# Two q buffers, another order of loads, and twelve unread products in a fused attention and MLP kernel

**Trace summary.** How to read it: one execution, slowest core, us unless ns; L and a number is a source line. 1 busy time by engine, 2 the same in 40 slices (tenths; PEclk the granted TensorE clock), 3 DMA queues, 4 the chain that set the end, 5 groups by cost and what they waited for, 6 DMA issues and landing times.

```text
span 530.9 us, 6937 instructions
## 1 busy us (share of the span) xinstructions
PE 474.9 (89%) x2588; PEld 421.9 (79%) x2588; DVE 309.2 (58%) x576; ACT 242.8 (46%) x516; POOL 74.5 (14%) x111
## 2 busy tenths in 40 slices
PE   7487877988699999898599999898999999899996
PEld 6254744766699999686499999877789999699996
DVE  5576867898245435899335533789956333783211
ACT  3276574867133433784423333386734332541221
POOL 0000000543000000164100000044500000470000
PEclk9898998999799999998989999999999999999999
DMA  8952110000400010000300002000000000000000
GB/s 234 353 147 69 48 30 0 26 1 3 113 1 0 1 37 24 14 26 1 107 7 2 1 0 61 0 19 19 1 1 1 16 0 16 13 1 1 15 16 12
DMA packets 14320, 19.09 MB, mean 36 GB/s; under 512 B 1360, under 2 KB 12368, under 8 KB 14288
## 3 DMA queue, kind: packets, MB, share of 16 engines
q1 hardware_dynamic: 14144, 18.66, 11.7%
q10 hardware_dynamic: 144, 0.00, 0.0%
HBM read 16.43 MB, written 2.23 MB: 35 GB/s over the span
## 4 chain that ended last, share of the span: by engine, by line
PE 66%; DVE 18%; ACT 7%; issue 4%; DMA 3%; SPq 1%; POOL 1%; DVEq 0%; ACTq 0%
PE bank L1041 18%; PE bank L1043 17%; PE bank L1042 17%; PE bank L1077 3%; PE bank L1090 3%; DVE den L819 3%; DVE val L911 2%; DVE k_lo L878 2%; PE bank L1100 2%; DMA kraw<-kT 2%; PE bank L1185 2%; PE bank L1124 2%; DVE bn L901 2%; PE bank L1186 2%; PE bank L1063 1%
## 5 line engine op out<-in xcount | busy, mean ns | idle before, releaser
L1041 PE MATMUL bank<-ws_hi,vn_hi 128*128 128x384 f32 (+1 forms) x384 | 130.5, 340 | 1.6 <-POOL vn_lo L483 1.2
L1042 PE MATMUL bank<-ws_lo,vn_hi 128*128 128x384 f32 (+1 forms) x384 | 127.6, 332 | 0.0
L1043 PE MATMUL bank<-ws_hi,vn_lo 128*128 128x384 f32 (+1 forms) x384 | 127.5, 332 | 0.0
L1041 PEld LDWEIGHTS bank<-ws_hi,vn_hi 128*128 128x128 f32 x384 | 73.5, 191 | 4.3 <-POOL vn_lo L483 2.1
L1042 PEld LDWEIGHTS bank<-ws_lo,vn_hi 128*128 128x128 f32 x384 | 73.6, 192 | 1.3
L1043 PEld LDWEIGHTS bank<-ws_hi,vn_lo 128*128 128x128 f32 x384 | 73.4, 191 | 0.0
L578 ACT ACTIVATE k<-bank 128x384 f32<-128x384 f32 (+1 forms) x96 | 45.0, 468 | 46.9 <-PE bank L1043 46.6
L476 POOL TENSOR_TENSOR rstd<-mv,scalars 128x1 f32<-128x1 f32 x36 | 8.2, 226 | 394.3 <-DVE mv L905 394.3
L615 ACT ACTIVATE u<-bank 128x384 f32<-128x384 f32 (+1 forms) x48 | 22.7, 473 | 89.1 <-PE bank L1043 89.0
L1041 PE MATMUL bank<-xk_hi,wk_hi 128*128 128x384 f32 (+1 forms) x96 | 41.3, 430 | 13.9 <-DVE xk_lo L845 13.9
L935 DVE TENSOR_TENSOR gt_lo<-gt,gt_hi 128x384 fp32r<-128x384 f32 (+1 forms) x48 | 25.6, 534 | 47.2 <-ACT gt_hi L501 47.2
(11 more groups left out here) (116 smaller groups left out, 916.8 us busy)
## 6 DMA issues: line engine op xcount, KB each, us to landing
ws<-wsT SPq DMA_DIRECT2D x8, 544.0 KB, 10.8
qraw<-qT SPq DMA_DIRECT2D x16, 192.0 KB, 3.4
vraw<-vx SPq DMA_DIRECT2D x4, 520.0 KB, 5.2
kraw<-kT SPq DMA_DIRECT2D x3, 544.0 KB, 4.5
outT<-ob SPq DMA_DIRECT2D x8, 192.0 KB, 1.9
qraw<-qT SPq DMA_DIRECT2D x8, 160.0 KB, 3.2
outT<-ob SPq DMA_DIRECT2D x4, 160.0 KB, 1.8
raw_both<-wsT SPq DMA_DIRECT2D x2, 272.0 KB, 16.1
```

What stands on the lines that cost most here:

```text
L1041: mm(dst, w[0], x[0], start=start, stop=False)
L1042: mm(dst, w[0], x[1], start=False, stop=False)
L1043: return mm(dst, w[1], x[0], start=False, stop=stop)
```

**Old kernel.**

- median of 3 runs: 536.72 us (532.74 to 537.07)
- the profiled execution: 533.05 us, span 530.9 us
- TensorE busy: 474.9 us, 89% of the span
- VectorE busy: 309.2 us, 58%
- ScalarE busy: 242.8 us, 46%
- GpSimd busy: 74.5 us, 14%
- chain that ended last: TensorE 66%, VectorE 18%, ScalarE 7%, issue 4%, DMA 3%
- DMA: 19.09 MB in 14320 packets, 12368 of them from 512 B to under 2 KB

**Computes.**

```python
# 1. linear attention, per head, r = 8
phi(x) = outer(S1 @ x, S2 @ x)            # 64 features
kv  = phi(k)^T v;  z = sum_s phi(k)
x   = (phi(q) kv) / (phi(q) z + 1e-6)
# 2. channel mix with a token shift
xk = mu_k * x + (1 - mu_k) * x_prev;  xr likewise with mu_r
y  = sigmoid(xr @ w_r) * (relu(xk @ w_k)**2 @ w_v)      # 128 -> 1024 -> 128
# 3. spatial gating
h   = relu(y @ w_in);  u, v = halves of h               # 512 + 512
v_n = (v - mean) / sqrt(var + 1e-6)
out = (u * (w_spatial @ v_n + b_spatial)) @ w_out       # w_spatial 1088 x 1088
```

**Change tried.** There are two q buffers with a semaphore each, and a q load waits for the features of the group before the last rather than the last. The queue of SyncE has another order: the first weights are w_k, w_in, w_out and the first tile of the spatial weights, `s12` goes to ScalarE's queue, v and two weights are laid out by the host so that a partition reads one piece, `load_q(i, 2)` is issued a pass earlier, and the stores of groups 0 and 1 stand ahead of it. In batch 0 ScalarE makes all squares, where it made every second. The splits of w_in and w_out and of the first spatial tile stand in the lead. Both den copies come before both numerator copies there. Behind the first attention TensorE makes twelve float32 products into bank `O` that nothing reads.

```diff
--- before.py
+++ after.py
@@ -64,7 +64,7 @@
 
 
 
-FIRST_SQUARES = "AD" * (UPS // 2)
+FIRST_SQUARES = "A" * UPS
 SQUARES = "".join("B" if at in (2, 4, 5, 6) else "S" for at in range(UPS))
 
 
@@ -86,12 +86,12 @@
 
 
 
-FIRST_HI = {0: "win", 1: "wout", 2: ("ws", 0), 4: ("ws", 1), 6: ("ws", 2), 8: ("ws", 3), 10: ("ws", 4),
-            12: ("ws", 5), 14: ("ws", 6), 16: ("ws", 7), 18: "both", 19: "bias", 20: "wv"}
-FIRST_LO = {0: "ones", 1: "win", 2: "wout", 3: ("ws", 0), 5: ("ws", 1), 7: ("ws", 2), 9: ("ws", 3), 11: ("ws", 4),
-            13: ("ws", 5), 15: ("ws", 6), 17: ("ws", 7), 19: "both", 20: "bias", 21: "wv"}
-
-WARM = 8
+FIRST_HI = {1: ("ws", 1), 4: ("ws", 2), 6: ("ws", 3), 7: ("ws", 4), 10: ("ws", 5), 13: ("ws", 6),
+            15: ("ws", 7), 18: "both", 19: "bias", 21: "wv"}
+FIRST_LO = {0: "ones", 1: ("ws", 0), 2: ("ws", 1), 5: ("ws", 2), 6: ("ws", 3), 7: ("ws", 4), 10: ("ws", 5),
+            14: ("ws", 6), 15: ("ws", 7), 18: "both", 20: "bias", 22: "wv"}
+
+WARM, WARM_MIX = 8, 12
 HEAD = 2
 HEAD_LAG = 4
 HEAD_END = NT + HEAD_LAG - 2
@@ -315,7 +315,7 @@
                  put(f"xk1_{n}_lo", [P, GMAX], F32R, at=u_at + 4 * GMAX * (2 * n + 1))) for n in range(2)]
     kab = [put(f"kab{g}", [P, 2, 3, H * R], F32) for g in range(NG)]
 
-    qraw = put("qraw", [P, PAIRS, GMAX], F32)
+    qraws = [put(f"qraw{n}", [P, PAIRS, GMAX], F32) for n in range(2)]
     qf = put("qf", [P, GMAX], F32)
     xT = put("xT", [P, 1 + GMAX], F32)
     den = put("den", [P, GMAX], F32)
@@ -338,7 +338,7 @@
     KV_COL = (0, P)
 
     sem_names = """w_q w_k w_v w_r w_in w_out w_s w_sp0 w_sp1 w_sp2 w_sp3 w_sp4 w_sp5 w_sp6 w_sp7 w_sp8 w_b w_mu
-        k_first0 k_first1 k_first2 k_in v_in q_in ob_free
+        k_first0 k_first1 k_first2 k_in v_in q_in0 q_in1 ob_free
         a_full a_drained kv_full nd_full down_used s_full out_used
         wk_hi_set wk_lo_set win_hi_set win_lo_set wout_hi_set wout_lo_set wv_hi_set wv_lo_set
         wsp_hi wsp_lo both_hi both_lo bias_hi bias_lo
@@ -402,18 +402,17 @@
             load_v(b)
 
         def load_v(b):
-            sp.dma_start(vraw[:, 0:FULL, :], vx[b, 0:FULL * P, :].rearrange("(t p) c -> p t c", p=P)) \
-              .then_inc(sm["v_in"], 16)
-            sp.dma_start(vraw[0:HALFT, FULL, :], vx[b, FULL * P:S, :]).then_inc(sm["v_in"], 16)
+            sp.dma_start(vraw[:, :, :], vx[b]).then_inc(sm["v_in"], 16)
 
         def load_q(b, g):
 
             t0, n = tok(g)
-            wait(sp, sm["qf_set"], PAIRS * (b * NG + g))
+            G = b * NG + g
+            wait(sp, sm["qf_set"], PAIRS * (G - 1))
             for half in range(2):
-                sp.dma_start(qraw[64 * half:64 * half + 64, :, 0:n],
+                sp.dma_start(qraws[G % 2][64 * half:64 * half + 64, :, 0:n],
                              qT[b, :, t0:t0 + n].rearrange("(c r) t -> r c t", c=PAIRS)) \
-                  .then_inc(sm["q_in"], 16)
+                  .then_inc(sm[f"q_in{G % 2}"], 16)
 
         def store(i, g):
 
@@ -421,19 +420,18 @@
             wait(sp, sm["ob_set"], i * NG + g + 1 - NG)
             sp.dma_start(outT[i - 1, :, t0:t0 + n], ob[:, 0:n]).then_inc(sm["ob_free"], 16)
 
-        sp.dma_start(s_small[:, :], s12).then_inc(sm["w_s"], 16)
         for g in range(NG):
             t0, n = tok(g)
             sp.dma_start(kraw[:, t0:t0 + n], kT[0, :, t0:t0 + n]).then_inc(sm[f"k_first{g}"], 16)
         load_q(0, 0)
         load_v(0)
         sp.dma_start(raw_wk[:, :], w_k).then_inc(sm["w_k"], 16)
+        sp.dma_start(raw_win[:, :], w_in).then_inc(sm["w_in"], 16)
+        sp.dma_start(raw_wout[:, :, :], w_out).then_inc(sm["w_out"], 16)
+        sp.dma_start(raw_ws[0][:, :], wsT[0:P, :]).then_inc(sm["w_sp0"], 16)
+        sp.dma_start(raw_wv[:, :, :], w_v).then_inc(sm["w_v"], 16)
         sp.dma_start(wr[:, :], w_r).then_inc(sm["w_r"], 16)
-        sp.dma_start(raw_wv[:, :, :], w_v.rearrange("(j p) n -> p j n", p=P)).then_inc(sm["w_v"], 16)
-        sp.dma_start(raw_win[:, :], w_in).then_inc(sm["w_in"], 16)
-        sp.dma_start(raw_wout[:, :, :], w_out.rearrange("(j p) n -> p j n", p=P)).then_inc(sm["w_out"], 16)
-        for s in range(2):
-            sp.dma_start(raw_ws[s][:, :], wsT[P * s:P * s + P, :]).then_inc(sm[f"w_sp{s}"], 16)
+        sp.dma_start(raw_ws[1][:, :], wsT[P:2 * P, :]).then_inc(sm["w_sp1"], 16)
         load_q(0, 1)
         for s in range(2, FULL):
             sp.dma_start(raw_ws[s][:, :], wsT[P * s:P * s + P, :]).then_inc(sm[f"w_sp{s}"], 16)
@@ -444,15 +442,19 @@
 
         def body(i, kind):
             chain, spatial, lead = KINDS[kind]
-            load_q(i, 2)
             if lead:
                 load_q(i + 1, 0)
                 load_kv(i + 1)
                 load_q(i + 1, 1)
             if spatial:
-                for g in range(NG):
-                    store(i, g)
-
+                store(i, 0)
+                store(i, 1)
+            if lead:
+                load_q(i + 1, 2)
+            if spatial:
+                store(i, 2)
+
+        load_q(0, 2)
         body(0, "first")
         for i in range(1, B - 1):
             body(i, "full")
@@ -500,6 +502,7 @@
         def copy(dst, src):
             return sc.activation(dst, src, ACT.Copy)
 
+        act.dma_start(s_small[:, :], s12).then_inc(sm["w_s"], 16)
         act.dma_start(mu[:, :], x_mu).then_inc(sm["w_mu"], 16)
         act.sem_inc(sm["ob_free"], 16)
 
@@ -555,16 +558,23 @@
                 wait(act, sm["nd_full"], PAIRS * G + p - overlap(kind))
                 copy(pair_place(kind, p)[1][:, 0:n], pb[:, 0:n]).then_inc(sm["a_drained"], 1)
 
-            def q_out(G, n, p):
+            def den_copy(G, n, p):
 
                 act.wait_ge(sm["nd_full"], PAIRS * G + p + 1)
                 if p == 0:
+                    wait(act, sm["x_set"], G)
+                sc.activation(den[64 * p:64 * p + 64, 0:n], pair_place(kind, p)[0][64:128, 0:n], ACT.Copy, bias=1e-6) \
+                  .then_inc(sm["den_out"], 1)
+
+            def num_copy(G, n, p):
+
+                if p == 0:
                     act.wait_ge(sm["x_prev"], G + 1)
-                    wait(act, sm["x_set"], G)
-                from_bank = pair_place(kind, p)[0]
-                sc.activation(den[64 * p:64 * p + 64, 0:n], from_bank[64:128, 0:n], ACT.Copy, bias=1e-6) \
-                  .then_inc(sm["den_out"], 1)
-                copy(xT[64 * p:64 * p + 64, 1:1 + n], from_bank[0:64, 0:n]).then_inc(sm["nd_out"], 1)
+                copy(xT[64 * p:64 * p + 64, 1:1 + n], pair_place(kind, p)[0][0:64, 0:n]).then_inc(sm["nd_out"], 1)
+
+            def q_out(G, n, p):
+                den_copy(G, n, p)
+                num_copy(G, n, p)
 
             def mix_hi(G, n, g):
                 act.wait_ge(sm["mix_b"], 2 * G + 1)
@@ -645,8 +655,13 @@
                 q_b(0, n, -1, 0)
                 q_b(0, n, -1, 1)
                 weight_hi(wk[0][:, :], raw_wk[:, :], "w_k", 16, "wk_hi_set")
-                q_out(0, n, 0)
-                q_out(0, n, 1)
+                split_hi("win")
+                split_hi("wout")
+                for p in range(PAIRS):
+                    den_copy(0, n, p)
+                for p in range(PAIRS):
+                    num_copy(0, n, p)
+                split_hi(("ws", 0))
                 mix_hi(0, n, 0)
                 return
             if kind == "last":
@@ -943,10 +958,12 @@
                 q_features(n, -1, 1)
                 weight_lo(wk[1][:, :], raw_wk[:, :], wk[0][:, :], "wk_hi_set", 1, "wk_lo_set")
                 kv_mask()
+                split_lo("win")
                 divide(0, n, 0)
                 divide(0, n, 1)
                 mix_k(0, n, 0)
                 mix_lo(0, n, 0)
+                split_lo("wout")
                 return
             if kind == "last":
                 square(-1)
@@ -1067,7 +1084,7 @@
             def k_values(g):
 
                 if g == 0:
-                    pe.wait_ge(sm["v_in"], 32 * (kb + 1))
+                    pe.wait_ge(sm["v_in"], 16 * (kb + 1))
                     wait(pe, sm["nd_out"], kb * NG * PAIRS)
                 pe.wait_ge(sm["kp_set"], kb * NG + g + 1)
                 features = kp_first[g] if kind == "lead" else kp
@@ -1082,11 +1099,11 @@
             def q_expand(G, n, g, p):
 
                 if p == 0:
-                    pe.wait_ge(sm["q_in"], 32 * (G + 1))
+                    pe.wait_ge(sm[f"q_in{G % 2}"], 32 * (G // 2 + 1))
                     if lead and g == NG - 1:
                         pe.wait_ge(sm["kv_f_set"], kb + 1)
                 wait(pe, sm["nd_out"], PAIRS * G + p - overlap(kind))
-                a = pair_place(kind, p)[0]
+                a, qraw = pair_place(kind, p)[0], qraws[G % 2]
                 mm(a[:, 0:n], sq[0:64, 0, :], qraw[0:64, p, 0:n], start=True, stop=True)
                 pb = bank(("b", g, p))
                 mm(pb[:, 0:n], sq[64:128, 1, :], qraw[64:128, p, 0:n], start=True, stop=True) \
@@ -1212,6 +1229,8 @@
                     k_values(g)
                 attend(0, n, -1, 0)
```

(9 more changed lines are left out.)

**Forecast.** After the first batch TensorE was taken to bound the kernel, stalling twice for the next batch's k. Gains of 15.5 + 1.5 + 2 + 4 = 23 us, less 1 to 2 us, gave 515 us, range 506 to 525.

**Effect.** Change in run time: -4.9%.

The changed kernel took 514.04 us as the median of 4 runs (506.05 to 517.06), the kernel before 535.84 us (532.74 to 537.07). The ratio is 0.9513, with a 95% interval of 0.9386 to 0.9639. The profiled execution took 512.53 us with a span of 510.6 us. The kernel before had 533.05 and 530.9 us there.

The account below looks back on a forecast made before the run.

Parts of the forecast that it names:

- The main cause: Next batch's k load waits behind a q load for the single q buffer; two buffers issue it some 10 us sooner.
- Its size: TensorE's two waits for k and the low clock behind each: 2 x (5.9 + 1.9), about 15.5 us gained.
- the low clock: After each k stall TensorE runs at granted clock 0.72 over 6.8 us, losing about 1.9 us more each time.
- The squares and the splits: First batch: TensorE waits 9.8 us for VectorE's squares; ScalarE making them and two splits moved to the lead give 4 us.
- The twelve products: Unread products before the first up product keep the clock full instead of 0.66 over 25 to 30 us, worth 2 us.
- The products' price: About 0.48 us each, together 5.7 us, inside TensorE's 6.49 us wait before the first up product at 23.31.
- The lead: TensorE waits for v before 10.11; longer pieces and one issue less ahead give 1 us, den copied first 0.5 us.
- The discount for a next limit: Taken off the summed gain of 23 us: 1 to 2 us for what becomes the next limit.
- The bad case: k lands late behind another queue wait; products at half clock delay first up 5 us; ScalarE limits first batch; 542 us.

**Why the prediction was right, and which of its terms were not.**

**The main cause: k stood behind a q load.** The forecast said that the k load of the next batch waits in SyncE's queue behind a q load for the single q buffer, that a second buffer lets it start some 10 us sooner, and that this is most of the gain. With the second q buffer and its wait alone, the kernel took 521.0 us beside 537.68 us, ratio 0.9658. With everything of the change kept and only the old wait put back, it took 529.83 us instead of 514.04 us, and two waits for k of 13.0 us in all returned. So this one wait is worth about 16 us of the 22 by the medians, and 18 of some 26 us by the ratios, and the queue's new order and the longer pieces of v are not what brings it. The mechanism was read off the program and two rows: the k load was issued at 132.61, although the low part by GpSimd that its own buffer waits for had started at 118.02 and ended at 119.31. In the run with the second buffer alone the load followed the end of that low part by 0.09 us. The Trainium skill's page "DMA: Bandwidth & Descriptors", section "Anatomy of one DMA — SWDGE (gpsimd) path", says that a semaphore wait happens on the issuing sequencer before dispatch, never in the DMA engines. The trace agrees: the loads behind the waiting q load were not issued until it was (q to 132.5, k at 132.61, v at 133.18).

**Its size was a little low, by the clock.** The forecast had 5.9 us of wait and 1.9 us of low clock for each pass, 15.5 us in all. Both passes lasted 128.3 and 128.8 us before, and 120.1 and 119.4 us with the second buffer alone, so 8.2 and 9.4 us less, 17.6 in all. Of that, TensorE's idle time gave 5.8 and 5.4 us, as forecast. Its busy time for the same products fell by 2.4 and 4.0 us, where the forecast had 1.9 twice. The term that was too small is the low clock. The forecast took the 0.72 over 6.8 us behind the first wait for both, but behind the second wait the trace of the kernel before has

```profile
265.30:272.00 6.70, 6.70 (x26) 6.70 (x27) 2.92 (x5) 0.33 (x1) 0.00 (x0) 0.59 0.08 22
```

which by the same reckoning is 2.7 us, and the clock was also low before that wait, 0.87 over 240 to 253 us. In the changed kernel's own profiled execution the pass of batch 1 gained only 5.9 us, because the clock was low at 80 to 90 us and at 110 to 115 us there. Another execution of it took 119.7 us for that pass.

**The squares and the splits: right together, not shown apart.** The forecast had 4 us for the first pass from both. The pass of batch 0 went from 65.4 us to 59.9 and 59.0 us in two executions of the changed kernel, and TensorE's idle time in it from 13.2 us to 8.9 and 7.5. With the splits back in the pass it was 61.4 us, at the same granted clock and with 10.6 us idle, so the splits are worth about 2 us in these single executions. With every second square on VectorE again it was 63.8 us, but TensorE was busy 4.9 us longer there at a low granted clock (0.87 against 0.95) and idle 1.0 us less, so that run doesn't price the squares. They are the likely part of the rest, since the kernel before waited 9.8 us for squares by VectorE and the changed one 1.9 us for those by ScalarE, but that is argued. In the whole time neither edit can be told from the changed kernel.

**The twelve products: the step that failed.** The forecast took the low clock at 25 to 30 us to be worth 2 us once the products fill TensorE's wait. They fill it, and the granted clock is 1.00 from 20 to 60 us. But without them the pass of batch 0 took 58.8 us at a granted clock of 0.57 up to 30 us, against 59.9 and 59.0 us with them. The wrong step was to count the clock of one window as time won for the pass. With the products the clock was low later, at 60 to 70 us and from 80 us, and without them it stayed at 1.00 from 30 us to the end of the pass. Over the whole pass the granted clock was 0.95 and 0.94 with them and 0.96 without, and TensorE was busy 51.0 and 51.6 us with them and 50.0 without. So in these executions the products did not remove low clock, it came elsewhere. Why it came there is open, and as the kernel before has low clock in that pass without the products (0.71 at 40 to 45 us), one execution without any isn't a rule. The pass also hides some clock: with the second buffer alone TensorE was busy 1.0 us longer in it than in the kernel before (53.2 against 52.2), and it took 65.4 us in both. The whole times (ratios 0.9495 without and 0.9497 with the products, intervals of about 0.5% and 0.9% to each side) can't exclude 2 us, so this rests on the stages of single executions.

**The products' price: right by luck.** The forecast had 0.48 us for each product and 5.7 us for twelve, and they took 6.22 us. It read the 36 records of 65 columns in 4.37 us as 36 products, but the program makes 18 products there (9 tiles, 2 pairs of heads), with two records each, as the twelve leave 24. Read so, the same scaling by columns gives 0.96 us each and 11.5 us. The wider products cost less for a column than that (0.26 us for a record of 256 columns, 0.12 us for one of 65), and the two errors cancelled.

**The lead: 1.5 us expected, none found between the two profiles.** v did come sooner, and the k-v products start at 9.65 instead of 10.11. But in the changed kernel's profiled execution the two attention products ran at a granted clock of 0.66 from 15 to 20 us and ended at 17.22. The reciprocals began at 17.77 against 17.75, and the first up product at 23.34 against 23.31. Copying both den halves first had no room to show, since the second half is read from the bank of the second, later product. Where the old lead had a like clock (0.68 from 15 to 20 us, with the second buffer alone) it was 24.2 us long, against 23.3 and 23.2 us of two new leads at 0.66, so about 0.9 us may be there under the clock. Six leads in the new order ran from 23.2 to 29.6 us, so this isn't shown.

**The sum.** 15.5 + 1.5 + 2 + 4 was 23 us less 1 to 2, against 21.8 us by the medians and some 26 us by the ratio. That the median came out within 1 us of the forecast is partly luck: two terms were too small (17.6 and 5.5 to 6.4 us, where the forecast had 15.5 and 4) and two showed nothing, and the executions of the changed kernel spread over 11 us. The discount for a next limit has no counterpart: apart from k, TensorE's waits behind 82 us are those of before. The bad case, k late behind another wait of the queue and products at half clock that delay the first up product, did not occur. The products ended at 23.23, 0.1 us before the first up product, but its input was ready only at 23.19, as it was at 23.17 before, so they delayed nothing.

**What to carry to other kernels.**

Where one queue issues loads for several buffers in program order, compare the issue time of a late load with the time at which its own buffer came free. A gap between the two is the wait of the load ahead of it, and one more buffer for that load takes it away (another place in the queue might too; no run here tried that alone). What it gives is not the gap but the stall of the engine that wants the load: here the gap was 13.3 us and the stall 5.9 us. Price a stall of TensorE with the busy stretch at low clock behind it too, and look at the clock of the whole stage, not of one window, before a change in it is counted as time. Where a product leaves several records, count products in the program before pricing one. When executions of one program differ by 2%, compare stretches between two fixed events rather than spans, and split each into busy and idle time, so that a change in clock isn't taken for the effect of an edit.

**What the runs showed of the hardware.**

The lead of the same program differs from one execution to the next by the clock. In the changed kernel it was 23.3 and 29.6 us long, and the same 36 records of k-v products took 4.37 and 8.13 us. In three variants of it, whose leads begin with the same products, they took 5.70 to 5.88 us, at a granted clock of 0.70 to 0.77 from 10 to 15 us. The whole time of the changed kernel spread from 505.17 to 517.06 us over ten runs, so single differences of 1% between kernels say little here. The Trainium skill's page "TensorE: Matmul & The Clock Gate", section "What's actually happening", says that the number of slow products at a kernel's start varies from run to run of one kernel, which these two leads bear out.

The record of the clock can be wrong. Over the 8.13 us of those products it showed full clock (windows of that execution):

```profile
10.00:15.00 5.00, 5.00 (x22) 3.75 (x19) 2.61 (x4) 3.39 (x5) 0.00 (x0) 1.00 1.02 405
15.00:20.00 5.00, 4.73 (x22) 4.42 (x21) 0.23 (x2) 0.00 (x0) 0.00 (x0) 1.00 1.07 238
```

The durations say otherwise. These records took 1.9 times as long as in the other execution. The 64x384 products just ahead of them took 1.01 and 0.84 us, as they did in the kernel before at a recorded 0.66 (20 to 30 us), and 0.48 to 0.59 us in the other execution. So this reads as the lower of the two levels, 1.2 instead of 2.4 GHz. The same page of the Trainium skill, section "Seeing it yourself", warns that the trace's clock events have been seen to be unreliable, and this trace agrees.
